# Zero writes inside the attention loop, late results added by VectorE from eight buffers, one unit at least for each expert, scatters ahead of low parts

**Trace summary.** How to read it: one execution, slowest core, us unless ns; L and a number is a source line. 1 busy time by engine, 2 the same in 40 slices (tenths; PEclk the granted TensorE clock), 3 DMA queues, 4 the chain that set the end, 5 groups by cost and what they waited for, 6 DMA issues and landing times.

```text
span 925.0 us, 15359 instructions
## 1 busy us (share of the span) xinstructions
PE 820.2 (89%) x4591; PEld 695.0 (75%) x4592; DVE 504.8 (55%) x951; ACT 373.8 (40%) x630; POOL 563.3 (61%) x381
## 2 busy tenths in 40 slices
PE   4899999999994199999999999999743889999994
PEld 4688888888884087979888797979532778888883
DVE  5888888888885363434343343425126444445551
ACT  3877778778772321312111111213344023443110
POOL 7576575765710678946354444538665877998474
PEclk9999999999997589999999999999867899999998
DMA  7643534345699977745444343447655756776322
GB/s 163 173 107 85 137 102 113 108 123 140 245 414 412 329 251 242 243 143 171 138 157 156 110 147 119 160 121 235 205 178 159 170 194 204 226 245 207 117 100 104
DMA packets 79354, 165.48 MB, mean 179 GB/s; under 512 B 28016, under 2 KB 28784, under 8 KB 78290
## 3 DMA queue, kind: packets, MB, share of 16 engines
q1 hardware_dynamic: 46146, 76.84, 27.1%
q10 hardware_dynamic: 26192, 65.54, 22.3%
q0 software_dynamic: 6976, 22.57, 7.7%
HBM read 107.86 MB, written 57.07 MB: 178 GB/s over the span
## 4 chain that ended last, share of the span: by engine, by line
PE 69%; DMA 8%; POOL 7%; SPq 4%; issue 4%; DVE 3%; ACT 3%; POOLq 0%; ACTq 0%; DVEq 0%
PE banks L1639 6%; PE banks L1637 6%; PE banks L1638 6%; PE banks L1675 5%; PE banks L1677 5%; PE banks L1676 5%; PE banks L1620 5%; PE banks L1621 5%; PE banks L1622 5%; PE banks L1440 4%; SPq L688 4%; PE banks L1462 3%; DMA raw_ring<-in_moe_w 3%; POOL arena L892 3%; PE banks L1463 3%
## 5 line engine op out<-in xcount | busy, mean ns | idle before, releaser
L892 POOL TENSOR_TENSOR arena<-raw_ring,arena 128x1024 fp32r<-128x1024 f32 x124 | 293.7, 2401 | 220.3 <-ACT arena L1103 219.8
L1103 ACT ACTIVATE arena<-raw_ring 128x1024 fp32r<-128x1024 f32 x128 | 133.6, 1058 | 392.7 <-POOL arena L892 139.2
L1276 DVE TENSOR_TENSOR arena<-banks,arena 128x384 fp32r<-128x384 f32 x192 | 99.1, 543 | 20.1 <-ACT arena L1032 20.1
L1270 DVE TENSOR_REDUCE top<-banks 128x1 f32<-128x768 f32 x96 | 91.1, 949 | 21.2 <-PE banks L1432 20.5
L1637 PE MATMUL banks<-arena 128*104 128x512 f32 x256 | 102.6, 401 | 0.0
L1675 PE MATMUL banks<-arena,split 128*128 x240 | 97.7, 407 | 5.2 <-DVE split L601 2.7
L1032 ACT ACTIVATE arena<-banks 128x384 fp32r<-128x384 f32 x192 | 84.9, 488 | 41.0 <-PE banks L1440 39.6
L1638 PE MATMUL banks<-arena 128*104 128x512 f32 x256 | 100.5, 392 | 0.0
L1677 PE MATMUL banks<-arena,split 128*128 x240 | 95.1, 396 | 0.0
L1676 PE MATMUL banks<-arena,split 128*128 x240 | 94.9, 395 | 0.0
L1049 ACT ACTIVATE tokens_and_shared<-banks,top 128x768 f32<-128x768 f32 x96 | 86.8, 904 | 15.2 <-DVE top L1270 14.8
(11 more groups left out here) (222 smaller groups left out, 1558.4 us busy)
## 6 DMA issues: line engine op xcount, KB each, us to landing
raw_ring<-in_moe_w ACTq DMA_DIRECT2D x125, 512.0 KB, 4.1
rows_by_slot<-arena SPq DMA_DIRECT2D x13, 960.0 KB
results_by_slot<-arena SPq DMA_DIRECT2D x11, 832.0 KB
raw_ring<-in_q SPq DMA_DIRECT2D x40, 192.0 KB, 3.6
raw_ring<-in_k SPq DMA_DIRECT2D x40, 192.0 KB, 3.9
results_by_slot<-tokens_and_shared SPq DMA_DIRECT2D x32, 208.0 KB
tokens_and_shared<-rows_by_slot SPq DMA_DIRECT2D x28, 208.0 KB
rows_by_slot<-arena SPq DMA_DIRECT2D x5, 1028.0 KB
```

Source lines behind the costliest of these rows:

```text
L892: gp.tensor_tensor(arena[:, lo:lo + PIECE], ring[:, slot * PIECE:(slot + 1) * PIECE], arena[:, hi:hi + PIECE].bitcast(F32), ALU.subtract). ...
L1103: act.activation(arena[:, hi:hi + PIECE], ring[:, slot * PIECE:(slot + 1) * PIECE], ACT.Copy).then_inc(w_high, 1)
```

**Starting point.**

| what | value |
|---|---|
| median of 3 runs | 929.22 us (926.3 to 931.22) |
| the profiled execution, its own time | 926.72 us |
| its span in the trace | 925.0 us |
| granted TensorE clock, mean over the span | 0.948 |
| TensorE busy | 820.2 us (89%) |
| GpSimd busy | 563.3 us (61%) |
| VectorE busy | 504.8 us (55%) |
| ScalarE busy | 373.8 us (40%) |
| moved by DMA | 165.48 MB, mean 179 GB/s; 414 GB/s in the fastest of 40 slices |
| TensorE busy in 300 to 330 us | 7.0 of 30 us |
| TensorE busy in 330 to 620 us | 290.0 of 290 us |
| TensorE busy in 660 to 685 us | 7.4 of 25 us |

**Reference program.**

```python
# attention: batch 2, 8 heads, 768 positions, 64 channels, 16 clusters
mask = argmax(q_n @ c_n) [:, None] == argmax(k_n @ c_n) [None, :]
attn = softmax(where(mask, q @ k.T / 8, -1e9)) @ v
x = attn.transpose(0, 2, 1, 3).reshape(1536, 512)
# first mixture: 8 experts, D 512, F 1024
noisy = x @ w_gate + log1p(exp(x @ w_noise)) * noise
top2, top2_w = the two largest of noisy and their softmax
x = sum over both of top2_w * (relu(x @ w1[e]) @ w2[e])
# second mixture: 8 experts, capacity 384 rows each
e = argmax(x @ w_gate2); keep the first 384 rows of each expert
out = softmax(x @ w_gate2)[e] * (relu(x @ w1b[e]) @ w2b[e])
```

**Patch.** More zero writes are issued in the attention loop: three in each round in place of one (two for the row buffer, one for the result buffer). The number of units is bounded by a unit for each expert more than fit, and the test of how many units an expert gets is `<=` in place of `<`. SyncE no longer loads a unit behind the last one. The late results get eight buffers, four of which are the units' row buffers (the second group waits until those are turned); neither ScalarE scales them nor GpSimd adds them, VectorE does both in one instruction for all twelve tiles. ScalarE makes the second half of the next weights' high parts after six early results in place of after twelve. In the second mixture GpSimd issues all scatters ahead of four low parts that stood between them.

```diff
-UNITS = (2 * N + E * (U - 1)) // U
+UNITS = 2 * N // U + E
-AHEAD = 4
+AHEAD = 8
...
-        x_first = shared[:, 3072:3072 + AHEAD * DM].rearrange("p (t d) -> p t d", t=AHEAD)
+        late_rows = [shared[:, 3072 + j * DM:3072 + (j + 1) * DM] for j in range(AHEAD - UB)] + unit_rows
...
-                                          in1=counts.unsqueeze(2).to_broadcast(steps), op0=ALU.mult, op1=ALU.is_lt))
+                                          in1=counts.unsqueeze(2).to_broadcast(steps), op0=ALU.mult,
+                                          op1=ALU.is_lt if s else ALU.is_le))
...
# sync: the attention loop, then the writes behind it
-                blank(rows[0][0:UNITS * U], ROW_BLANK, r - 1)
+                blank(rows[0], ROW_BLANK, r - 1)
+                blank(rows[0], ROW_BLANK, r + HEADS // 2 - 3)
+                blank(hidden_out[-(-N // U) * U:], RESULT_BLANK, r - 1)
             load_v(HEADS - 1, 1)
-                    (rows[0][0:UNITS * U], ROW_BLANK, range(HEADS // 2 - 1, ROW_BLANKS)), (rows[1][0:SPARE * P], 4 * WIDE, range(SPARE // 4)),
+                    (rows[1][0:SPARE * P], 4 * WIDE, range(SPARE // 4)),
-                    (hidden_out[-(-N // U) * U:], RESULT_BLANK, range(RESULT_BLANKS)),
+                    (hidden_out[-(-N // U) * U:], RESULT_BLANK, range(HEADS // 2 - 1, RESULT_BLANKS)),
...
# sync: the units
-            with sp.Fori(3, units + 1) as u:
+            with sp.Fori(3, units) as u:
                 store_unit(u - 2)
                 load_unit(u)
+            store_unit(units - 2)
+            sp.wait_ge(z.tile_turned, UB * units)
+            sp.sem_inc(z.x_landed, 16 * UB)
             store_unit(units - 1)
...
# gpsimd: late results
+                        if g == 1:
+                            units = gp.value_load(meta[0:1, COUNT:COUNT + 1], min_val=LEAST_UNITS, max_val=UNITS)
+                            gp.wait_ge(st[0].tile_turned, UB * units + UB)
+                            gp.sem_inc(passed, 1)
                         for t in group:
                             need(gp, combined, t - AHEAD + 1)
-                            gather_results(gp, 1, t, x_first[:, t % AHEAD, :]).then_inc(gathered_late[t], 16)
-                        for t in group:
-                            gp.wait_ge(scaled_late, t + 1)
-                            gp.tensor_tensor(x_tiles[:, t, :], x_first[:, t % AHEAD, :], x_tiles[:, t, :], ALU.add
-                                             ).then_inc(combined, 1)
+                            gather_results(gp, 1, t, late_rows[t % AHEAD]).then_inc(gathered_late[t], 16)
...
# gpsimd: scatters of the second mixture
                         for t in range(3 * p, 3 * p + 3):
                             scatter(t, 0)
-                        low_parts(1, 1, 1, PIECES // 2 + p, PIECES // 2 + p + 1)
+                    low_parts(1, 1, 1, PIECES // 2, PIECES)
...
# scalar
                     for t in range(NT):
+                        if t == NT // 2:
+                            high_parts(1, 0, 0, (1, 1), free=units_done(upto, whole), start=PIECES // 2)
                         act.wait_ge(gathered[t], 16)
                         act.activation(x_tiles[:, t, :], x_tiles[:, t, :], ACT.Copy,
                                        scale=gates[:, 0, t:t + 1]).then_inc(scaled_early, 1)
-                    high_parts(1, 0, 0, (1, 1), free=units_done(upto, whole), start=PIECES // 2)
-                    for t in range(EARLY):
-                        act.wait_ge(gathered_late[t], 16)
-                        act.activation(x_first[:, t % AHEAD, :], x_first[:, t % AHEAD, :], ACT.Copy,
-                                       scale=gates[:, 1, t:t + 1]).then_inc(scaled_late, 1)
...
# vector
                     def combine(t):
-                        dve.wait_ge(combined, t)
+                        dve.wait_ge(scaled_early, t + 1)
                         dve.wait_ge(gathered_late[t], 16)
-                        dve.scalar_tensor_tensor(out=x_tiles[:, t, :], in0=x_first[:, t % AHEAD, :],
+                        dve.scalar_tensor_tensor(out=x_tiles[:, t, :], in0=late_rows[t % AHEAD],
                                                  scalar=gates[:, 1, t:t + 1], in1=x_tiles[:, t, :],
                                                  op0=ALU.mult, op1=ALU.add).then_inc(combined, 1)
+                    combine(0)
+                    combine(1)
                     for t in range(NT):
-                        if t >= NT - 2 * (NT - EARLY) + 2 and t < NT - 2:
+                        if t < NT - 2:
                             combine(t + 2)
                         low_turned(dve, z, t)
```

More of the change, by code:

```diff
@@ L51 @@
 R = U // UB
-UNITS = (2 * N + E * (U - 1)) // U
-LEAST_UNITS = -(-2 * N // U)
+UNITS = 2 * N // U + E
+LEAST_UNITS = max(E, -(-2 * N // U))
 HALF = 2 * DB * F
@@ L62 @@
 RESULT_BLANKS = (UNITS - -(-N // U)) * U * DM // P // RESULT_BLANK
-BLANKS = ROW_BLANKS + RESULT_BLANKS + SPARE // 4 + NT // 4 + 3
+assert ROW_BLANKS == HEADS - 3
+BLANKS = ROW_BLANKS + 1 + RESULT_BLANKS + SPARE // 4 + NT // 4 + 3
 GROUPS = 2
@@ L77, in build @@
     rows = [nc.dram_tensor(f"rows_by_slot_{s}", shape, F32, kind="Internal").ap()
-            for s, shape in enumerate(([(UNITS + 1) * U, DM], [TILES * P, WIDE]))]
+            for s, shape in enumerate(([UNITS * U, DM], [TILES * P, WIDE]))]
     token_rows = [nc.dram_tensor(f"rows_by_token_{s}", [1 + N, DM], F32, kind="Internal").ap() for s in range(2)]
@@ L277, in build @@
         scaled_early = sem("scaled_early")
-        scaled_late = sem("scaled_late")
         combined = sem("combined")
@@ L569, in first_lower @@
                                   arena[:, hi:hi + PIECE].bitcast(F32), ALU.subtract).then_inc(w_low, 1)
-            dve.sem_inc(z.y_copied, UB)
+            dve.sem_inc(z.y_copied, 2 * UB)
             for b in range(UB):
@@ L737, in store_unit @@
                 for b in range(UB):
-                    sp.wait_ge(z.y_copied, UB * u + b + 1 + UB)
+                    sp.wait_ge(z.y_copied, UB * u + b + 1 + 2 * UB)
                     sp.dma_start(hidden_out[bass.ds(u * U + b * R, R), :], y_rows[b % 2][0:R]).then_inc(z.y_stored[b % 2], 16)
@@ L1628, in unit_down @@
                             pe.wait_ge(w_low, PIECES * e + PIECES)
-                        pe.wait_ge(z.y_copied, UB * u + b + 1)
+                        pe.wait_ge(z.y_copied, UB * u + b + 1 + UB)
                         for f in range(FB):
```

**After the run.** Change in run time: -3.1%.

| | before | after |
|---|---|---|
| median | 928.72 us (926.3 to 931.22, 4 runs) | 899.35 us (898.0 to 902.42, 4 runs) |
| the profiled execution, its own time | 926.72 us | 898.0 us |
| its span | 925.0 us | 896.2 us |
| granted TensorE clock | 0.948 | 0.963 |
| TensorE busy | 820.2 us | 819.3 us |

The ratio is 0.9688, with a 95% interval of 0.9652 to 0.9724: faster. TensorE does the same work, so what went is its idle time.

A forecast was written before the change was run, and what follows sets the result against it. Two gaps in TensorE's work, one before each expert stage, carry the forecast: 11 + 16 + 2.5 (scatters) = 29.5 us off, less 1.5 us for colliding transfers, 929.2 - 28 = 901 us, range 893 to 911.

The forecast's parts named there:

- The first gap: TensorE's gap before expert stage one: weights arrive during attention, the first gather waits only for its index; 11 us saved.
- the 28 us of the drained volume: Zero writes behind attention: about 11.5 MB stay of 23 MB, some 28 us less to drain at 414 GB/s; not counted as saving.
- The loop holds its pace with the zero writes in it: Attention loop: moved writes stand behind each round's loads, drain in about 7 of its 33 us; attention should hold pace.
- The strongest way to a slower time: Attention loop: 12.5 MB moved in delay query and key loads, 30 us exposed, about 931 us; slower 0.02, within 0.5% 0.03.
- The second gap: TensorE's gap before the second expert stage, last block's copy (663.03) to last router split (699.74): about 16 us saved.
- the pace of 1.44 us a tile: Second gap: gathers run through at 1.25 us each, VectorE paces with two additions, then about 1.44 us a tile.
- the 20 forecast (663 to 683): Second gap: last unit's final block copied at 663.03, last router tile split near 683 after the change.
- The scatters: Second mixture's scatters: two moved subtractions hide under the place-and-gate store anyway, the one at 737.35 does not; 2.5 us saved.
- the 1.5 us kept back for transfers that collide: Whole kernel: 1.5 us taken off the 29.5 us sum of savings for transfers that now collide.
- The unit for each expert: Expert units: the changed unit count changes nothing unless a count is a multiple of 416.

**Why the prediction was right.**

The forecast was 901 us in a range of 893 to 911; measured were 899.35 us, 0.9688 of before (0.9652 to 0.9724).

**The main cause.** Two idle gaps of TensorE, one ahead of each mixture of experts, became shorter. With the zero writes alone put back behind the attention loop the kernel took 911.05 us, with the late results alone handled as before it took 912.53 us, against 899.35 to 899.65: some 11.5 and 13 us (by the ratios to the kernel before beside each, 14 to 15 and 15 to 16). The order of the scatters gives 3 to 4 us within an execution, though its time of 900.6 us when put back is too near to tell. Luck helped the total, as said below.

**The first gap: 11 us, not the 28 us of the drained volume.** Right, in size and in reason. The forecast said that the first weights would no longer queue behind all 23 MB of zeros, that ScalarE's high parts and GpSimd's subtractions would then fit beside the routing, and that the gather would stop at its index. After the change the first gather of token rows follows the cast of its index by 1.16 us in place of 11.34: 10.2 us. With the writes back it follows by 12.54 us, and ScalarE waits 15.0 us for the weights again. The first weights were issued 25 us sooner (254.12 in place of 279.42 us); what is beyond the 10 lay beside attention and routing, which take their time anyway. The forecast counted 14 writes taken from behind the loop; the traces show 25 before and 12 after, so 13 (one piece is written twice inside the loop), which changes nothing.

**The loop holds its pace with the zero writes in it.** Right. The strongest way to a slower time had been that they delay the query and key loads, for 931 us. TensorE was busy 201.6 of the 205 us from 33 to 238 us (201.8 before), with the transfer engines at 0.58 of their time in place of 0.43.

**The second gap: about 16 us.** The mechanism was right and the size was not: from the last unit's copy to the last router split it went from 36.7 to 24.4 us, 12.3 us (24.7 us when the kernel after was profiled again). The term that was off is the pace of 1.44 us a tile, set by VectorE alone. It took each gather to be there in time and TensorE to keep its full clock, and neither held. VectorE waited 3.5 us in all for three late gathers. They landed in 6.2 us (median; 4.9 in the second profile) where 3.7 had been usual, because the stores of the finished token rows, which come faster now, share the transfer engines with them: with those stores held until all sums were made, a gather landed in 3.6 us. Then TensorE's granted clock was 0.51 from 663 to 673 us, and a tile took 2.22 us of its time with no idle between. With the stores held the clock stayed at 1.00, most tiles took 1.4 to 1.5 us, as forecast, and the stretch was 19.4 us, near the 20 forecast (663 to 683). Of the 5 us between the two, 2.6 had built up by the seventh of twelve tiles, from the gathers, and the rest came nearly all at the lower clock. Whether the late gathers also brought the clock down stays open: in the second profile of the kernel after it had fallen before any of them was late.

The forecast named three pieces of this part together: eight buffers, the addition on VectorE, ScalarE's earlier high parts. With four buffers the stretch was 24.7 us, with ScalarE's order put back 25.4 us, and executions that differ in neither took 22.6 to 24.7. So those two give 3 us or less each, and what remains, some 9 to 11 us, is that GpSimd no longer adds between its gathers and ScalarE no longer scales for it. That follows by exclusion and was not run alone.

**The scatters: 2.5 us.** Under the measured 4.1 us (212.4 to 208.3 us from index to end; 212.6 with the old order put back). Of the three subtractions that stood among the scatters the forecast counted only the last, the one behind GpSimd's wait for the store of places and gates. Before, that store landed in 9.8 us, and GpSimd still waited 0.62 us for it with two subtractions ahead, so these two hid. After the change it lands in 7.3 us. With the subtractions put back, GpSimd came to the gather that reads it without a wait, so those ahead of it cost time as well.

**The total, and the 1.5 us kept back for transfers that collide.** The terms came to 10.2 us (for 11), 12.3 (for 16) and 4.1 (for 2.5), 26.6 in place of 29.5. Another 2.2 us of the 28.8 between the two spans lie in stretches that no term names (1.2 ahead of the index, 0.8 in the units, 0.25 in the routing), and the same kernel's two profiles differ by about as much there. So that 28 us forecast met 29.4 measured is in part luck: the second gap's shortfall of 3.7 us was balanced by the reserve of 1.5, by the scatters' surplus of 1.6 and by differences no larger than noise.

**The unit for each expert** was held to change nothing unless a count is a multiple of 416. The units' stretch, from the first gather to the last copy, was 346.2 us before and 345.4 to 346.8 in all kernels after: nothing to be seen.

**What to carry to other kernels.**

Price a transfer that moves off a queue by the wait that it ends, up to the next wait behind it, and not by its bytes: some 12 MB of zero writes were worth 10 us here, since the gather's index came next. Work between gathers on the engine that issues them delays every gather behind it: the part that took the additions off GpSimd gained 12 us, of which twice the buffers and a start 5 us sooner explain 3 us each at most. When a chain gets faster, the stores at its end come sooner too and may slow the loads at its head, so compare the time from issue to landing in both traces. And look at the granted clock before a wait is blamed for a whole loss: short waits of TensorE can be followed by a stretch at the lower clock, here 10 us long, in which TensorE sets the pace.

**What the runs showed of the hardware.**

- Three writes of zeros in each round of 33 us (960, 960 and 832 KB), queued behind that round's loads, cost the loop nothing: 175 GB/s and a share of 0.58 with TensorE as busy as before (201.6 of 205 us).
- The same gather of 128 rows took 3.6 us to land beside little other traffic and 4.9 to 6.2 us beside twelve stores of 256 KB. The Trainium skill ("DMA: Bandwidth & Descriptors", "Queues, rings and completion order") states that a transfer engine takes turns between the queues, which these figures fit.
- TensorE's granted clock fell to 0.51 inside the second gap in the kernel after (663 to 673 us, behind idle times of 0.84 and 2.00 us) and stayed at 1.00 with the stores held. At the lower level a tile's turning and routing took 2.22 us of TensorE, at the higher 1.4 to 1.5 us from tile to tile.
- GpSimd's subtractions, now beside VectorE's routing, took 9.27 us for four, as they had with VectorE waiting (9.25), and the routing's steps took the same times: its largest, a tensor_tensor of 128x1536 elements, 1.76 us in both traces.
- The same kernel's profiled executions differ by 4 us in span (896.2 and 900.3), as much as the scatters' whole effect. Stretches between two events of one execution repeated better: from index to end within 1.1 us over seven executions (208.2 to 209.3), from last copy to last split within 2.1 over four of the same code (22.55 to 24.67), where the clock fell at different moments.
